# q and k loaded in 32 by 32 strips and turned in place by VectorE, scores in two stacked passes

## The edit

q and k of tiles 1 to 11 arrive in 32 by 32 blocks, 16 transfers a tile for each, placed so that VectorE's transpose within blocks finishes the turn in place. q arrives in both halves of the rows. The scores of a head are two products over 128 rows: k's high half and low half are stacked, q's high half stands against both, then its low half. The scale and sign of the scores move into VectorE's bias operation. The bounds of the mask are worked out on one row and spread by a small product. Tile 0 is still transposed by TensorE, in parts, with q loaded twice. The staged-ahead weight units go from 8 to 6.

```diff
-    AHEAD = 8
+    AHEAD = 6
...
+            q_blk = sb("q_blk", [P, H, P], at=scratch)
+            qD = sb("qD", [P, 2, 2, H, P], F32R, at=scratch)
+            kS = sb("kS", [P, 2, PAIRS, 2, W], F32R, at=scratch)
...
             def load_q(n):
+                if n > 2:
+                    sp.wait_ge(q_lo_ready, q_buf_before(n))
+                for strip in range(P // GLOB):
+                    rows = slice(strip * GLOB, (strip + 1) * GLOB)
+                    for i in range(P // GLOB):
+                        sp.dma_start(q_buf(n)[rows, :, i * GLOB:(i + 1) * GLOB], tile_of(q_b, n)[strip % 2, i]
+                                     ).then_inc(q_loaded[q_buf(n) is q_blk], 16)
...
             def load_k(n):
+                if n > 1:
+                    sp.wait_ge(kT_ready, n + 1)
+                else:
+                    sp.wait_ge(k0_turned, 2)
+                for strip in range(P // GLOB):
+                    rows = slice(strip * GLOB, (strip + 1) * GLOB)
+                    for i in range(P // GLOB):
+                        sp.dma_start(k_t[rows, :, i * GLOB:(i + 1) * GLOB], tile_of(k_b, n)[strip // 2, strip % 2, i]
+                                     ).then_inc(k_loaded, 16)
...
+            sp.dma_start(q_twice[:, :, 0, :], tile_of(q_v, 0)).then_inc(q0_loaded, 16)
+            sp.dma_start(k_first, tile_of(k_v, 0)).then_inc(k0_loaded, 16)
             load_v(0)
+            load_q(1)
+            load_k(1)
+            load_q(2)
             sp.dma_start(gain[:], g_ln.partition_broadcast(P)).then_inc(gain_loaded, 16)
...
+            def q_lo(n):
+                pool.wait_ge(q_hi_ready, n + len(FIRST_Q))
+                nc.gpsimd.tensor_tensor(qD[:, n % 2, 1], q_buf(n)[:], qD[:, n % 2, 0].bitcast(F32),
+                                        ALU.subtract).then_inc(q_lo_ready, 1)
...
                 for a in range(2):
-                    mm = three(pe, ps[:, s_bank(g), a * w:(a + 1) * w], qT_hi[:, n % 2, pair, a, :],
-                               qT_lo[:, n % 2, pair, a, :], kT_hi[:, n % 2, pair, W - w:W],
-                               kT_lo[:, n % 2, pair, W - w:W], True, True)
+                    for half in range(2):
+                        mm = pe.matmul(ps[:, s_bank(g), a * w:(a + 1) * w], qD[:, n % 2, half, 2 * pair + a, :],
+                                       kS[:, n % 2, pair, a, W - w:W], start=half == 0, stop=half == 1)
...
+            warm_up(5)
+            turn_first_q(0)
+            turn_first_k(0)
+            turn_first_q(1)
+            turn_first_q(2)
+            turn_first_k(1)
+            pe.wait_ge(row_ready, 1)
+            pe.wait_ge(ones_set, 1)
+            pe.matmul(ps[:, S_BANK, 0:4], ones, limit_row[0:1, :], start=True, stop=True).then_inc(limits_spread, 1)
+            scores(0)
...
+            def q_hi(n):
...
+                for h in (0, H // 2):
+                    c = nc.scalar.copy(qD[:, n % 2, 0, h:h + H // 2], q_buf(n)[:, h:h + H // 2])
...
+            def k_hi(n):
+                act.wait_ge(k_turned, n)
+                for a in range(2):
+                    rows = slice(a * D, (a + 1) * D)
+                    c = nc.scalar.copy(kS[rows, n % 2, :, a, P:W], k_t[rows])
...
+            def turn_q(n):
+                dve.wait_ge(q_loaded[q_buf(n) is q_blk], 256 * ((n + 1) // 2 if n <= CT + 1 else n - CT + 1))
+                V.transpose(q_buf(n)[:], q_buf(n)[:]).then_inc(q_turned, 1)
...
+            def turn_k(n):
+                dve.wait_ge(k_loaded, 256 * n)
+                V.transpose(k_t, k_t).then_inc(k_turned, 1)
...
+            def k_lo(n):
+                dve.wait_ge(k_hi_ready, n + 2)
+                for a in range(2):
+                    here, there = slice(a * D, (a + 1) * D), slice((1 - a) * D, (2 - a) * D)
+                    c = V.tensor_tensor(kS[there, n % 2, :, a, P:W], k_t[here],
+                                        kS[here, n % 2, :, a, P:W].bitcast(F32), ALU.subtract)
```

More of the change, by code:

```diff
@@ L180, in extra_of, with q_step, k_step @@
             if g >= ALONE:
[L182 to L186, removed]
-            else:
-                kind, n = (("k", n + 1), ("x", n - 2), ("q", n + 2), ("", 0))[j]
-            return (kind, n) if kind and 0 <= n < TT else ("", 0)
+                n = n - 1 if j == (2 if g < STEPS else 1) else -1
+            else:
+                n = {PAIRS * 2 + 1: 0, PAIRS * 3 + 1: 1, PAIRS * CT: 2, PAIRS * CT + 1: 3}.get(g, -1)
+            return ("x", n) if 0 <= n < TT else ("", 0)
+        def q_step(n):
+            g = PAIRS * (n - 1)
+            return g if n == 1 or g >= ALONE else g - 1
+        def k_step(n):
+            return PAIRS * (n - 1) + 2
         alone_extras = [g for g in range(ALONE) if extra_of(g)[0]]
-        turned_at = {extra_of(g): g for g in range(ALONE + ROUNDS)}
         limits_loaded = sem("limits_loaded")
         warm_set = sem("warm_set")
-        limits_ready = sem("limits_ready")
+        ones_set = sem("ones_set")
+        row_ready = sem("row_ready")
+        limits_spread = sem("limits_spread")
+        limitf_ready = sem("limitf_ready")
         early_hi = sem("early_hi")
@@ L201, in build @@
         gain_loaded = sem("gain_loaded")
-        q_loaded = sem("q_loaded")
+        q_loaded = [sem(f"q_loaded{i}") for i in range(2)]
         k_loaded = sem("k_loaded")
-        q_zeroed = sem("q_zeroed")
+        q0_loaded = sem("q0_loaded")
+        k0_loaded = sem("k0_loaded")
         v_loaded = [sem(f"v_loaded{i}") for i in range(3)]
@@ L212, in build @@
         k_turned = sem("k_turned")
-        qT_ready = sem("qT_ready")
+        q0_turned = sem("q0_turned")
+        k0_turned = sem("k0_turned")
+        q0_ready = sem("q0_ready")
+        q_lo_ready = sem("q_lo_ready")
         kT_ready = sem("kT_ready")
@@ L323, in build, with q_buf, q_buf_before, q_load_step @@
         rel_of_window, rel_of_first, key_number = (x[:, TT - 4, a:b] for a, b in ((0, W), (W, W + P), (W + P, W + 2 * P)))
+        def q_buf(n):
+            return q_early if n % 2 and n <= CT + 1 else q_blk
+        def q_buf_before(n):
+            return n - 2 if n <= CT + 1 else n - 1
+        def q_load_step(n):
+            return PAIRS * CT if n == CT + 2 else PAIRS * (q_buf_before(n) - 1) + 1
+        q_twice = probs[:].rearrange("p n a (c r d) -> p (n a c) r d", r=2, d=D)
+        k_t = xc[:, 1, :].rearrange("p (b c) -> p b c", b=PAIRS)
+        k_first = xc[:, 1, :].rearrange("p (h d) -> p h d", h=H)
+        ones = xc[0:1, 0, 0:P]
+        unkeyed, beyond0 = x[:, TT - 1, P:2 * P], x[:, TT - 1, 2 * P:3 * P]
         back_of_window, back_of_first = x[:, TT - 2, 0:W], x[:, TT - 2, W:W + P]
@@ L436, in _ @@
                 for n in range(1, TT):
-                    for kind, load in (("k", load_k), ("q", load_q)):
-                        g = turned_at.get((kind, n - 1), -1)
-                        if u == unit_at(g + (1 if g < ALONE else 2)):
+                    for load, g in ((load_q, q_load_step(n) if n > 2 else -1), (load_k, k_step(n - 1) if n > 1 else -1)):
+                        if g >= 0 and u == unit_at(g + (1 if g < ALONE else 2)):
                             load(n)
@@ L534, in window @@
                     pool.wait_ge(k_window, n - 1)
[L535 to L541, removed]
+                new, old = kS[:, n % 2].rearrange("p b a c -> p (b a) c"), kS[:, (n + 1) % 2].rearrange("p b a c -> p (b a) c")
+                if i:
+                    at = P if i == 1 else 0
+                    nc.gpsimd.tensor_copy(new[:, :, 0:GLOB], old[:, :, at:at + GLOB])
+                copy = nc.gpsimd.tensor_copy(new[:, :, GLOB:P], old[:, :, P + GLOB:W])
                 copy.then_inc(k_window, 1)
+            def q_lo(n):
+                pool.wait_ge(q_hi_ready, n + len(FIRST_Q))
+                nc.gpsimd.tensor_tensor(qD[:, n % 2, 1], q_buf(n)[:], qD[:, n % 2, 0].bitcast(F32),
+                                        ALU.subtract).then_inc(q_lo_ready, 1)
             def patch_v(n):
@@ L571, in _ @@
                 if g < ALONE:
-                    if g % 2 == 0 and g < 2 * AHEAD:
+                    if g % PAIRS == 1 and g // PAIRS + 1 < TT:
+                        q_lo(g // PAIRS + 1)
+                    if g % PAIRS >= 2 and g < 2 * AHEAD:
                         split_lo(next(units))
@@ L592, in _, with turn_first_q, turn_first_k @@
         def _(pe):
[L593 to L603, removed]
+            def turn_first_q(part):
+                h0, h1, bank, at = FIRST_Q[part]
+                pe.wait_ge(q0_loaded, 32)
+                for h in range(h0, h1):
+                    mm = pe.transpose(ps[:, bank, at + (h - h0) * P:at + (h - h0 + 1) * P],
+                                      q_twice[:, h].rearrange("p r d -> p (r d)"), ident[:])
+                mm.then_inc(q0_turned, 1)
+            def turn_first_k(part):
+                b0, b1, bank, at = FIRST_K[part]
+                pe.wait_ge(k0_loaded, 16)
+                for b in range(b0, b1):
```

(145 more changed lines are left out.)

106 lines of the change are left out of this document (37 added, 69 removed).

## What the kernel has to compute

```python
# q, k, v: (2, 8, 768, 64) f32; n_global 8, n_local 96
scores = q @ k.T / 8 - slope[h] * dist          # masked to 8 global keys and 96 back
a = softmax(scores)                             # per head
x = (a @ v) as (2, 768, 512)
x = x + relu(layernorm(x) * g_ln @ w_ch1) @ w_ch2          # 512 -> 2048 -> 512
u = x + (relu(x.T @ w_tok1) @ w_tok2).T                    # 768 -> 256 -> 768
out = u + relu(u @ w_ch1b) @ w_ch2b                        # 512 -> 1536 -> 512
```

## Baseline

| | before |
|---|---|
| time, median of 3 runs | 626.53 us (626.17 to 626.59) |
| the profiled execution: time, span | 626.31 us, 624.4 us |
| TensorE busy | 605.4 us (97%) |
| VectorE, ScalarE, GpSimd busy | 273.9, 237.0, 232.5 us |
| DMA packets; under 512 bytes | 81,591; 39,952 |
| chain that ended last | TensorE 89%, VectorE 5%, issue 2%, ScalarE 2% |

### Profiler output for the unedited kernel

How to read it: one execution, slowest core, us unless ns; L and a number is a source line. 1 busy time by engine, 2 the same in 40 slices (tenths; PEclk the granted TensorE clock), 3 DMA queues, 4 the chain that set the end, 5 groups by cost and what they waited for, 6 DMA issues and landing times.

```text
span 624.4 us, 8550 instructions
## 1 busy us (share of the span) xinstructions
PE 605.4 (97%) x3064; PEld 512.1 (82%) x3064; DVE 273.9 (44%) x698; ACT 237.0 (38%) x525; POOL 232.5 (37%) x241
## 2 busy tenths in 40 slices
PE   3999899999999999998999999999999999999997
PEld 3888788888888888887888887878888888888886
DVE  3489367556668676643330114671131212221112
ACT  2677556545554645543454445411121011110110
POOL 7555357454656564454667775400000000000000
PEclk9999999999999999999999999999999999999999
DMA  6544343353333332223455554000000100010001
GB/s 135 135 117 93 87 112 101 90 147 83 104 85 101 85 87 76 88 73 84 152 143 144 138 148 135 17 1 0 2 1 0 68 0 0 0 68 0 1 0 68
DMA packets 81591, 46.40 MB, mean 74 GB/s; under 512 B 39952, under 2 KB 72208, under 8 KB 81552
## 3 DMA queue, kind: packets, MB, share of 16 engines
q1 hardware_dynamic: 81264, 45.89, 26.9%
q10 hardware_dynamic: 288, 0.00, 0.0%
HBM read 42.73 MB, written 3.15 MB: 73 GB/s over the span
## 4 chain that ended last, share of the span: by engine, by line
PE 89%; DVE 5%; issue 2%; ACT 2%; DMA 1%; POOL 1%; ACTq 0%; DVEq 0%
PE ps L586 27%; PE ps L588 27%; PE ps L587 27%; PE ps L676 5%; DVE probs L1176 1%; PE ps L796 1%; PE ps L596 1%; PE ps L654 1%; DMA limits<-in_n_local 1%; PE ps L608 1%; ACT probs L932 1%; PE ps L602 1%; POOL w_lo_a L516 1%; DVE qT_lo L1202 1%; DMA stage<-in_moe_w_ch 0%
## 5 line engine op out<-in xcount | busy, mean ns | idle before, releaser
L516 POOL TENSOR_TENSOR w_lo_a<-stage,w_hi_a 128x512 fp32r<-128x512 f32 x94 | 122.2, 1321 | 24.5 <-ACT w_hi_a L898 23.7
L586 PE MATMUL ps<-xT_hi,w_hi_a 128*128 128x512 f32 (+1 forms) x240 | 93.9, 391 | 2.8 <-DVE hT_lo L1271 1.7
L586 PE MATMUL ps<-w_hi_a,hT_hi 128*128 128x512 f32 x232 | 93.7, 404 | 0.0
L588 PE MATMUL ps<-xT_hi,w_lo_a 128*128 128x512 f32 (+1 forms) x240 | 93.6, 390 | 0.0
L587 PE MATMUL ps<-xT_lo,w_hi_a 128*128 128x512 f32 (+1 forms) x240 | 93.4, 389 | 0.0
L588 PE MATMUL ps<-w_hi_a,hT_lo 128*128 128x512 f32 x232 | 90.8, 392 | 0.0
L587 PE MATMUL ps<-w_lo_a,hT_hi 128*128 128x512 f32 x232 | 90.5, 390 | 0.0
L1374 DVE SCALAR_TENSOR_TENSOR hT_lo<-ps,hT_hi 128x512 fp32r<-128x512 f32 x36 | 24.9, 692 | 149.4 <-ACT hT_hi L1041 149.4
L1041 ACT ACTIVATE hT_hi<-ps 128x512 fp32r<-128x512 f32 x36 | 21.5, 598 | 170.2 <-PE ps L588 170.2
L1194 DVE STREAM_TRANSPOSE probsT<-probs 32x256 f32<-32x256 f32 (+1 forms) x212 | 70.5, 333 | 4.1 <-ACT probs L932 1.2
L522 POOL TENSOR_TENSOR hT_lo<-h_full,hT_hi 128x512 fp32r<-128x512 f32 x29 | 37.5, 1294 | 92.0 <-ACT hT_hi L973 92.0
(11 more groups left out here) (108 smaller groups left out, 996.5 us busy)
## 6 DMA issues: line engine op xcount, KB each, us to landing
stage<-in_moe_w_ch SPq DMA_DIRECT2D x120, 256.0 KB, 2.9
q_raw<-in_q SPq DMA_DIRECT2D x12, 256.0 KB, 3.5
k_raw<-in_k SPq DMA_DIRECT2D x12, 256.0 KB, 3.6
vt<-in_v SPq DMA_DIRECT2D x12, 256.0 KB, 3.2
out<-x SPq DMA_DIRECT2D x12, 256.0 KB, 2.2
stage<-in_moe_w_tok SPq DMA_DIRECT2D x6, 256.0 KB, 2.8
gain<-in_moe_g_ln SPq DMA_DIRECT2D x1, 256.0 KB, 5.1
limits<-in_n_global ACTq DMA_DIRECT2D x1, 1.0 KB, 3.3
```

The lines of the kernel that those rows point to most:

```text
L516: nc.gpsimd.tensor_tensor(w_lo(u), stage[:, u % 3, :], w_hi(u).bitcast(F32), ALU.subtract).then_inc(split, 1)
L586: pe.matmul(dst, a_hi, b_hi, start=first, stop=False)
L588: return pe.matmul(dst, a_lo, b_hi, start=False, stop=last)
```

## On the chip

Change in run time: +8.9%.

| | before | after |
|---|---|---|
| time, median | 626.56 us (626.17 to 627.49, 4 runs) | 682.60 us (679.68 to 685.31, 4 runs) |
| ratio, 95% interval | | 1.089 (1.0863 to 1.0917) |
| the profiled execution: time, span | 626.31 us, 624.4 us | 679.68 us, 677.9 us |
| TensorE busy | 605.4 us (97%) | 615.9 us (91%) |
| DMA packets; under 512 bytes | 81,591; 39,952 | 132,684; 91,044 |

The last two lines, read from the timelines, cut the run into three stretches. Attention alone became 38.6 us longer, the rounds up to the last tile 14.0 us longer (226.6 against 212.6 us), and the rest, which the change does not touch, stayed (344.0 against 343.1 us).

What follows compares the result with a forecast made beforehand. TensorE was taken to bound the rounds without idle time, while in attention alone TensorE, VectorE and ScalarE wait in turn. The terms -18 - 2 + 5 = -15 us gave 611 us, range 599 to 627 us.

Steps and rivals of the forecast that it cites:

- the cost and the overlap of the loads: q and k loads on the weights' queue: 32 issues cost 12 us a tile; attention alone loses 5 us beside the start.
- They mostly fit: In the rounds, where a tile lasts about 25 us, the 12 us of load issues a tile mostly fit.
- The prediction's sentence on the slower side: Issue queue paces first stretch at 17 us a tile, starves later splits: 25 us against 18 gained, about 633 us; slower 0.17.
- The gain on TensorE: In the rounds, transposes and score passes taken from TensorE save 12 and 6 us, together 18 us.
- The transposes: Eight transposes a tile leave TensorE at about 0.25 us each; six tiles inside the rounds give 12 us.
- The 0.11 us of a score pass: One of three score passes a head leaves TensorE, about 0.11 us each; 28 steps in the rounds give 6 us.
- GpSimd has room: GpSimd takes an added 2.6 us subtraction a tile, for which it has room.
- The 2 us at the start: At the start the first scores wait for less VectorE work, saving about 2 us more.

## Looking back

### Why the prediction was wrong

"Attention alone" is the stretch before the first layer-one product; "the rounds" run from there to the last attention tile.

The main cause of the 56 us is the time to issue the loads on SyncE's queue. With the same pieces brought by 6 transfers a tile instead of 32, and every instruction behind them unchanged, the kernel took 633.2 us instead of 682.6: 49 us came back, 22 in attention alone, which ended at 85.4 instead of 107.3 us, and 26 in the rounds (200.3 instead of 226.6 us). Doubling the length of the pieces on top changed nothing (634.1 us), and giving the kernel before 32 transfers a tile cost it 16 us with no other change (642.8 us, one run). So most of the loss is the time that the issues take and their place in the queue, not the bytes or the pieces. The 6 transfers also reach 128 rows each in place of 32; number and shape were not taken apart. The new work on the engines has a smaller share, named below.

- The step that failed is the cost and the overlap of the loads: "32 cost 12 us a tile ... there they mostly fit ... no gain there beside the start and 5 us lost". The price came from one issue of 0.37 us, which was no small job but a whole tile of k (256 KB). In blocks of sixteen a strip of 32 rows took 0.48 us for k and 0.48 to 0.55 us for q, so a tile takes about 16 us of the queue. And a tile of attention alone lasted not 14 us but 10 to 11 us. That stretch ran 38.6 us longer, not 5; with 6 transfers it was still 16.7 us longer, so about 22 us of it are the loads'. The length of a tile is read from the loads of k in the kernel before (SyncE's timeline; the last two rows are of the rounds):

```profile
27.74 0.37 SPq L363 DMA_DIRECT2D k_raw<-in_k  x1
38.81 0.55 SPq L363 DMA_DIRECT2D k_raw<-in_k  x1
48.90 0.37 SPq L363 DMA_DIRECT2D k_raw<-in_k  x1
59.18 0.55 SPq L363 DMA_DIRECT2D k_raw<-in_k  x1
...
108.61 0.52 SPq L363 DMA_DIRECT2D k_raw<-in_k  x1
136.71 0.51 SPq L363 DMA_DIRECT2D k_raw<-in_k  x1
```
- "They mostly fit" in the rounds was the larger error. A total of 16 us does fit into the 28 us that a tile of the rounds took before, but q and k come in two blocks with two weights between: for 16.4 us the weights stand behind them. With 6 transfers for tiles 1 to 5 alone the kernel took 664.4 us (one run) against 633.2 us with 6 for all: 31 us for the rounds' loads, in place of nothing. GpSimd's idle time before its splits went from 24.5 to 71.9 us and was 30.8 us with 6 transfers throughout; TensorE idled 16.5 of the 226.6 us of the rounds, where it had idled 0.4 of 212.6. The number of issues alone does not do this: the kernel before with 32 transfers a tile, issues of 0.35 to 0.37 us and four weights between k and q, lost nothing in the rounds (212.6 us). Which of the longer issues, the closer blocks and the 6 staged weight units instead of 8 makes the difference was not tried apart. The prediction's sentence on the slower side, a queue that paces the first stretch and starves the splits in each later tile, named this mechanism but priced the run at 633 us.
- The Trainium skill, in "Perfetto Trace Analysis", section "What "DMA-bound" means", says that a kernel can be bound on the DMA sequencer, seen as a track solid with DMA slices. The trace agrees: SyncE's timeline shows issues almost without a gap up to 83.7 us, at a DMA share of 0.44 to 0.62. The section names large descriptors as what matters there. Pieces twice as long changed nothing here (633.2 and 634.1 us), but they were tried only where the queue was no longer solid; fewer issues with the same pieces took 49 us off.
- The gain on TensorE was real and smaller: 18 us forecast, 12.3 us measured in the rounds once the issues were few (200.3 against 212.6 us). The transposes were mis-sized. Four took 1.08 us at the start of the run, which I read as 0.25 us each; in the rounds four took 0.61 us with their ends, about 0.11 us apart. The 0.11 us of a score pass holds for the rounds, but not for the rows that the prediction cites: there two neighbouring passes start 0.22 us apart (12.24 and 12.46 us). By the spacing in the rounds the sum is 48 x 0.11 + 56 x 0.11 = 11.4 us, an estimate. Rows of the kernel before, in the rounds:

```profile
105.46 0.61 PE L602 MATMUL ps<-ident,k_raw 128*128 128x128 f32 x4
...
107.35 0.27 PE L587 MATMUL ps<-kT_lo,qT_hi 128*128 128x128 f32 x1
107.46 0.28 PE L588 MATMUL ps<-kT_hi,qT_lo 128*128 128x128 f32 x1
107.57 0.27 PE L586 MATMUL ps<-kT_hi,qT_hi 128*128 128x128 f32 x1
```

- "GpSimd has room" held for its total and failed for its place. With 6 transfers the kernel still ended 6.6 us behind the one before, since attention alone was 16.7 us longer. Leaving out q's low half there (all but 8 columns, tiles 1 to 5) brought the time to 624.3 us: about 9 of those 17 us hang on this subtraction of 2.4 us a tile. In the trace VectorE's operation on 128 by 8 numbers stretched from 0.17 to 3.27 us while GpSimd worked through the copies of k for the next tile's window and that subtraction; without it the four such operations took 2.5 us instead of 6.2. That is 3.7 us; the same run also let the next q load start earlier and had a higher granted clock, and the shares of these are not known.
- The 2 us at the start did not come: the first scores began at 12.56 us instead of 11.57, as the bounds, spread by a product behind the transposes, reached VectorE at 10.06 us instead of 5.85.
- About 8 us of attention alone are open. Forming k one step earlier did not bring them (625.6 against 624.3 us). The granted clock, 1.00 throughout before, fell to 0.59 between 40 and 60 us of the changed kernel, mostly the lower of its two levels, 1.2 of 2.4 GHz, behind a stretch in which TensorE was busy 13 of 24 us; forming the product of probabilities and values twice, in the kernel with 6 transfers, left it at 0.66, so its own price could not be measured.

### What to carry to other kernels

Price a load by its issues as well as its bytes: multiply their number by the issue time in the timeline of the queue, compare that with the shortest stage, and look at what stands behind each block in the same queue. A block of issues that fits into the average can still starve what is queued behind it, so spread it or shorten it. Putting the loads on another engine's queue was not tried here. When work moves to an engine with room, look at whose operations run at the same time as the new piece, not only at the busy share.

### What the runs showed of the hardware

The issue time did not follow the size of the load. In blocks of sixteen an issue took 0.48 us for 16 KB and 0.48 to 0.55 us for 32 KB, both in 128-byte pieces, and 0.35 us for 16 KB in 256-byte pieces; single loads of 256 KB in 256-byte pieces took 0.37 us and up. The issues of 128 KB, 32 columns over all 128 rows, mostly took 0.37 to 1.25 us each, with a median of 0.54 us for k and 0.59 us for q in its main buffer, and six of them were still far cheaper in sum than 32 strips.

VectorE waited inside an operation for several operations of GpSimd in a row. The timelines of the kernel with 6 loads, VectorE's and then GpSimd's:

```profile
60.48 3.27 DVE L1335 TENSOR_SCALAR recip<-sums 128x8 f32<-128x8 f32 x1
63.78 0.20 DVE L1337 RECIPROCAL recip<-recip 128x8 f32<-128x8 f32 x1
```

```profile
60.23 0.39 POOL L576 CAST kS<-kS 128x256 fp32r<-128x256 f32 x1
60.57 0.82 POOL L577 CAST kS<-kS 128x768 fp32r<-128x768 f32 x1
61.36 2.35 POOL L583 TENSOR_TENSOR qD<-q_blk,qD 128x1024 fp32r<-128x1024 f32 x1
```

The VectorE operation starts 0.25 us after GpSimd's first copy and ends at 63.75 us, 0.04 us after GpSimd's third operation. The Trainium skill, in "SBUF — State Buffer", section "SBUF: two separate sides", says that GpSimd and VectorE, in those VectorE operations that use the second pair of ports too, share that pair under an exclusive lock, held for a whole instruction. The trace agrees that one waits in full for the other, and shows a wait over three instructions that followed each other without a gap. What lets VectorE in is not shown: with k one step earlier the same operation ended at 37.55 us, behind the subtraction, though GpSimd's next operation had started at 37.43 us.
